# The last batch of a fused attention and mixture kernel: its epilogue as one written order of steps

**Trace summary.** One profiled execution on the slowest core, in us unless ns is written; L12 is line 12 of the kernel. 1 busy time (PEld: TensorE's weight loads), 2 busy tenths in 40 slices (PEclk: granted clock), 3 DMA queues, 4 the chain that ended last, 5 costly groups with the idle time before them and its releaser, 6 DMA issues.

```text
span 585.0 us, 11660 instructions
## 1 busy us (share of the span) xinstructions
PE 548.8 (94%) x4473; PEld 468.8 (80%) x4473; DVE 348.0 (59%) x831; ACT 259.3 (44%) x774; POOL 130.4 (22%) x131
## 2 busy tenths in 40 slices
PE   6999999999999999999999999999999999998786
PEld 5777889989766799898866799898876799996555
DVE  1677856676779513676788622576778723344561
ACT  2774743556435531545533551455543551114242
POOL 3650800021312250013221250012322060000110
PEclk9999999999999999999999999999999999999879
DMA  9732046310000115121000014221000010000002
GB/s 219 198 92 74 1 126 152 77 29 21 2 1 2 72 23 120 41 55 28 3 0 2 37 47 113 62 46 31 8 2 1 34 49 1 1 1 1 1 0 82
DMA packets 73413, 27.13 MB, mean 46 GB/s; under 512 B 68624, under 2 KB 68624, under 8 KB 73360
## 3 DMA queue, kind: packets, MB, share of 16 engines
q1 hardware_dynamic: 68848, 24.38, 16.4%
q10 hardware_dynamic: 4512, 2.02, 1.4%
HBM read 21.67 MB, written 4.72 MB: 45 GB/s over the span
## 4 chain that ended last, share of the span: by engine, by line
PE 73%; DVE 15%; ACT 7%; issue 3%; POOL 1%; DVEq 0%; POOLq 0%; ACTq 0%
PE acc L1248 32%; PE wide L1248 14%; PE turned L1417 4%; PE wide L1320 4%; PE wide L1341 3%; PE turned L1361 3%; PE turned L1374 3%; DVE xt L1080 2%; PE turned L1391 2%; PE turned L1459 2%; ACT probs L877 2%; PE turned L1281 2%; DVE probs L1054 1%; DVE nmax L1023 1%; PE wide L1305 1%
## 5 line engine op out<-in xcount | busy, mean ns | idle before, releaser
L789 POOL TENSOR_TENSOR probs<-probs,rec 96x768 f32<-96x768 f32 (+1 forms) x16 | 21.7, 1354 | 203.1 <-DVE rec L1038 203.1
L870 ACT ACTIVATE probs<-wide,nmax 96x128 f32<-96x128 f32 (+1 forms) x176 | 61.3, 368 | 8.9 <-DVE nmax L1019 8.8
L885 ACT ACTIVATE pt<-turned 128x384 f32<-128x384 f32 (+3 forms) x64 | 30.8, 480 | 72.9 <-PE turned L1374 36.7
L877 ACT ACTIVATE probs<-wide,nmax 128x128 f32<-128x128 f32 (+4 forms) x72 | 39.0, 551 | 52.2 <-DVE nmax L1023 41.5
L798 POOL TENSOR_TENSOR probs<-probs,weight 128x128 f32<-128x128 f32 (+4 forms) x36 | 26.9, 767 | 155.6 <-DVE weight L1061 155.6
L1248 PE MATMUL wide<-w_tok_hi,z_hi 128*128 128x288 f32 x216 | 47.4, 300 | 0.0
L1248 PE MATMUL wide<-w_tok_hi,z_lo 128*128 128x288 f32 x216 | 46.0, 293 | 0.0
L1248 PE MATMUL wide<-w_tok_lo,z_hi 128*128 128x288 f32 x216 | 45.9, 293 | 0.0
L1023 DVE TENSOR_REDUCE nmax<-wide 128x1 f32<-128x128 f32 (+4 forms) x72 | 32.8, 512 | 16.9 <-PE wide L1346 16.9
L1248 PE MATMUL acc<-xu_hi,w_ch_hi 128*128 128x288 f32 x128 | 39.2, 306 | 2.0 <-DVE xu_lo L1150 2.0
L815 POOL TENSOR_TENSOR z_lo<-absf,z_hi 128x512 fp32r<-128x512 f32 x20 | 26.4, 1319 | 63.8 <-ACT z_hi L933 63.8
(11 more groups left out here) (190 smaller groups left out, 1479.5 us busy)
## 6 DMA issues: line engine op xcount, KB each, us to landing
raw_q<-in_q SPq DMA_DIRECT2D x32, 128.0 KB, 2.4
out<-o_sb SPq DMA_DIRECT2D x16, 256.0 KB, 2.0
raw_k<-in_k SPq DMA_DIRECT2D x28, 128.0 KB, 2.5
raw_v<-in_v SPq DMA_DIRECT2D x64, 31.5 KB
raw_v<-in_v SPq DMA_DIRECT2D x14, 120.0 KB
raw_r<-in_moe_w_tok_r SPq DMA_DIRECT2D x1, 1152.0 KB, 6.2
stage<-in_moe_w_theta ACTq DMA_DIRECT2D x2, 512.0 KB, 9.0
raw_i<-in_moe_w_tok_i SPq DMA_DIRECT2D x1, 1024.0 KB, 7.9
```

The source lines that it names most:

```text
L789: g.tensor_tensor(pr, pr, rec[0:rows, 1, 0:nt].unsqueeze(2).broadcast_to([rows, nt, w]), ALU.mult).then_inc(s["probs_pool"], 1)
L870: e = a.activation(probs[0:rows, hh, t * P:t * P + w], wide[slot][0:rows, t * P:t * P + w], ACT.Exp, bias=nmax[0:rows, hh, t:t + 1], accum ...
L877: e = a.activation(probs[:, hh, to0:to0 + n], wide[slot][:, at0:at0 + n], ACT.Exp, bias=nmax[:, hh, j:j + 1], accum_out=sums[:, hh, j:j + 1])
L885: ins = a.activation(dst, src, ACT.Copy)
```

**Starting point.**

- time, median of 3: 584.98 us
- profiled execution, its own time: 586.84 us
- span of the profile: 585.0 us
- TensorE busy: 548.8 us (94%)
- VectorE busy: 348.0 us (59%)
- ScalarE busy: 259.3 us (44%)
- GpSimd busy: 130.4 us (22%)
- granted TensorE clock, mean: 0.991

**Computes.**

```python
# 1: x = masked attention(q, k, v), heads side by side: [4, 576, 512]
theta = x @ w_theta
y = einsum('ts,bsd->btd', w_tok_r, x * cos(theta)) + einsum('ts,bsd->btd', w_tok_i, x * sin(theta))
u = x + y
x = u + maximum(u @ w_ch, 0)                      # "channel"
# 2: mixture, E = 4 experts, head size 64
logits = x @ w_gate                               # top 2 of 4, softmax over them
for e in range(E):
    q, k, v = x @ wq[e], x @ wk[e], x @ wv[e]     # "qk" and "v"
    a = causal softmax(q @ k.T / 8)
    out += (gate of e) * (a @ v @ wo[e])          # "scores", "turn", "values", "out"
```

**Modification.** The epilogue is no longer made by attention_steps; it is one list, written out, that all engines follow. The products are the same. The first channel block is run with its second half: slices 0 to 2 of both, then slice 3 of both. The first two tiles of v are cut likewise. The fifth tile of v, and the gate of its tokens, come after the first unit's values; the rank and gate chains are emitted for tiles 0 to 3 and again for tile 4. The qk products of the second pair, evictions, turns and output tiles stand at other places of the order.

```diff
+RESULT = {"theta": 2, "v": 2, "channel": 3}
 def result(step):
-    return step[:2] if step[0] == "theta" else step
+    return step[:RESULT.get(step[0], len(step))]
+def chunks(step):
+    return step[len(result(step)):] or (0, KC)
...
-FILL_LAST = [
-    [halves("qk", 1)],
-    [halves("qk", 3)],
-    [],
-    [],
-    [[], out_of(0), out_of(1)],
-    [[], [], [], at_once(out_of(2, 3, 4))],
+
+EPILOGUE = [
+    ("channel", 0, 0, 0, 3), ("channel", 0, 1, 0, 3), ("channel", 0, 0, 3, 4), ("channel", 0, 1, 3, 4),
+    ("done", "channel", 0, 0), ("done", "channel", 0, 1), ("x2hi", 0), ("channel", 1, 0), ("x2lo", 0),
+    ("done", "channel", 1, 0), ("channel", 1, 1), ("channel", 2, 0), ("done", "channel", 1, 1), ("channel", 2, 1),
+    ("channel", 3, 0), ("x2hi", 1), ("done", "channel", 2, 0), ("done", "channel", 2, 1), ("x2hi", 2),
+    ("channel", 3, 1), ("x2lo", 1), ("done", "channel", 3, 0), ("x2lo", 2), ("done", "channel", 3, 1), ("x2hi", 3),
+    ("x2lo", 3), ("v", 0, 0, 3), ("v", 1, 0, 3), ("v", 0, 3, 4), ("v", 1, 3, 4), ("v", 2), ("v", 3), ("done", "v", 0),
+    ("done", "v", 1), ("done", "v", 2), ("done", "v", 3), ("qk", 0, 0), ("rank", 0, 4), ("done", "qk", 0, 0),
+    ("qk", 0, 1), ("qk", 2, 0), ("done", "qk", 0, 1), ("done", "qk", 2, 0), ("gexp", 0, 4), ("qk", 2, 1),
+    ("done", "qk", 2, 1), ("scores", "s3", 0, 0), ("qk", 1, 0), ("done", "qk", 1, 0), ("max", "s3", 0, 0, 0),
+    ("max", "s3", 0, 0, 1), ("qk", 1, 1), ("exp", "s3", 0, 0, 0), ("exp", "s3", 0, 0, 1), ("gate", 0, 4),
+    ("norm", "s3", 0, 0, 0), ("done", "qk", 1, 1), ("qk", 3, 0), ("norm", "s3", 0, 0, 1), ("scores", "s3", 1, 0),
+    ("max", "s3", 1, 0, 0), ("turn", "s3", 0, 0, 0), ("done", "qk", 3, 0), ("qk", 3, 1), ("turn", "s3", 0, 0, 1),
+    ("exp", "s3", 1, 0, 0), ("max", "s3", 1, 0, 1), ("done", "qk", 3, 1), ("norm", "s3", 1, 0, 0),
+    ("exp", "s3", 1, 0, 1), ("norm", "s3", 1, 0, 1), ("values", "s3", 0, 0), ("scores", "s3", 0, 1),
+    ("max", "s3", 0, 1, 0), ("turn", "s3", 1, 0, 0), ("turn", "s3", 1, 0, 1), ("max", "s3", 0, 1, 1), ("v", 4),
+    ("exp", "s3", 0, 1, 0), ("norm", "s3", 0, 1, 0), ("exp", "s3", 0, 1, 1), ("norm", "s3", 0, 1, 1),
+    ("values", "s3", 1, 0), ("scores", "s3", 1, 1), ("max", "s3", 1, 1, 0), ("turn", "s3", 0, 1, 0),
+    ("exp", "s3", 1, 1, 0), ("done", "v", 4), ("turn", "s3", 0, 1, 1), ("max", "s3", 1, 1, 1),
+    ("norm", "s3", 1, 1, 0), ("exp", "s3", 1, 1, 1), ("norm", "s3", 1, 1, 1), ("values", "s3", 0, 1), ("rank", 4, 5),
+    ("scores", "s3", 2, 0), ("turn", "s3", 1, 1, 0), ("max", "s3", 2, 0, 0), ("out", 0), ("gexp", 4, 5),
+    ("gate", 4, 5), ("max", "s3", 2, 0, 1), ("done", "out", 0), ("turn", "s3", 1, 1, 1), ("exp", "s3", 2, 0, 0),
+    ("exp", "s3", 2, 0, 1), ("out", 1), ("done", "out", 1), ("norm", "s3", 2, 0, 0), ("out", 2),
+    ("norm", "s3", 2, 0, 1), ("values", "s3", 1, 1), ("turn", "s3", 2, 0, 0), ("turn", "s3", 2, 0, 1),
+    ("values", "s3", 2, 0), ("out", 3), ("done", "out", 2), ("done", "out", 3), ("out", 4), ("done", "out", 4),
 ]
-EPILOGUE = attention_steps(
-    S3_BY_PAIR, [x for o in range(KC) for x in at_once(channel(o)) + x2(o)] + at_once(v_of(0, 1, 2, 3, 4)) + [("rank",)]
-    + at_once(halves("qk", 0)) + [("gexp",), ("gate",)] + at_once(halves("qk", 2)), FILL_LAST)
...
 # TensorE, channel and qk (v is changed alike)
-                    o, h = step[1:]
-                    slot = free("acc", 0)
+                    o, h = step[1:3]
+                    kc0, kc1 = chunks(step)
+                    if kc0 == 0:
+                        note[result(step)] = uses[0]
+                        free("acc", 0)
+                    slot = note[result(step)][0]
...
-                    for kc in range(KC):
+                    for kc in range(kc0, kc1):
...
-                    ins.then_inc(full["acc"][slot], 1)
-                    note[step] = uses[0]
+                    if kc1 == KC:
+                        ins.then_inc(full["acc"][slot], 1)
 # VectorE, rank and gate: each operation on [:, lo:hi] with lo, hi = step[1:]
```

More of the change, by code:

```diff
@@ L62 @@
 EVICTED = ("channel", "qk", "v", "theta", "out", "wtok")
+RESULT = {"theta": 2, "v": 2, "channel": 3}
 def result(step):
-    return step[:2] if step[0] == "theta" else step
+    return step[:RESULT.get(step[0], len(step))]
+def chunks(step):
+    return step[len(result(step)):] or (0, KC)
 def done(steps):
-    return [("done",) + result(x) for x in steps if x[0] in EVICTED and x[3:] in ((), (KC,))]
+    return [("done",) + result(x) for x in steps if x[0] in EVICTED and chunks(x)[1] == KC]
 def at_once(steps):
@@ L156 @@
 S3_UNITS = [("s3", g, pr) for g in range(LAST) for pr in range(E // 2)] + [("s3", LAST, 0)]
-S3_BY_PAIR = [("s3", g, pr) for pr in range(E // 2) for g in range(LAST)] + [("s3", LAST, 0)]
 def pairs_of(g, pr):
@@ L257 @@
     [v_of(4), halves("qk", 0)[:1], halves("qk", 0)[1:]],
-    [halves("qk", 2)[:1] + [("rank",)], [("gexp",)] + halves("qk", 2)[1:], halves("qk", 1)[:1] + [("gate",)]],
+    [halves("qk", 2)[:1] + [("rank", 0, NT)], [("gexp", 0, NT)] + halves("qk", 2)[1:], halves("qk", 1)[:1] + [("gate", 0, NT)]],
     [halves("qk", 1)[1:], halves("qk", 3)[:1], halves("qk", 3)[1:]],
@@ L269 @@
 BODY = [("load",)] + attention_steps(S1_UNITS + S3_UNITS, PREP[:1] + at_once(channel(0)) + PREP[1:] + x2(0), FILL) + WAVE[1:]
-FILL_LAST = [
-    [halves("qk", 1)],
-    [halves("qk", 3)],
-    [],
-    [],
-    [[], out_of(0), out_of(1)],
-    [[], [], [], at_once(out_of(2, 3, 4))],
-]
-EPILOGUE = attention_steps(
-    S3_BY_PAIR, [x for o in range(KC) for x in at_once(channel(o)) + x2(o)] + at_once(v_of(0, 1, 2, 3, 4)) + [("rank",)]
-    + at_once(halves("qk", 0)) + [("gexp",), ("gate",)] + at_once(halves("qk", 2)), FILL_LAST)
-RANK_OPS, GATE_OPS = 7, 6
+EPILOGUE = [
[4 more added lines that the diff above has]
+    ("channel", 3, 1), ("x2lo", 1), ("done", "channel", 3, 0), ("x2lo", 2), ("done", "channel", 3, 1), ("x2hi", 3),
[13 rows of a table added]
+    ("norm", "s3", 1, 1, 0), ("exp", "s3", 1, 1, 1), ("norm", "s3", 1, 1, 1), ("values", "s3", 0, 1), ("rank", 4, 5),
[4 more added lines that the diff above has]
+    ("values", "s3", 2, 0), ("out", 3), ("done", "out", 2), ("done", "out", 3), ("out", 4), ("done", "out", 4),
+]
+RANK_OPS, GATE_OPS = 7, 5
 def psum_uses(step):
@@ L297, in psum_uses @@
         return ["wide"] * 2
-    if k == "theta":
-        return ["acc"] if step[2:3] in ((), (0,)) else []
+    if k in ("theta", "channel", "v"):
+        return ["acc"] if chunks(step)[0] == 0 else []
     if k == "wave":
         return ["wide"] * 2 + ["acc"] * 2 if step[1:4] in ((0,), (0, 0), (0, 0, 0)) else []
-    return {"out": ["acc"], "products": ["turned"], "mix": ["wide"], "channel": ["acc"],
-            "qk": ["acc"], "v": ["acc"], "tail": ["turned"]}.get(k, [])
+    return {"out": ["acc"], "products": ["turned"], "mix": ["wide"],
+            "qk": ["acc"], "tail": ["turned"]}.get(k, [])
 def qk_dmas(p):
@@ L335, in events @@
         return {"zc": 1}
+    if k == "gate":
+        return {"gate": GATE_OPS + (step[2] == NT)}
     if k == "split":
@@ L341, in events @@
     return {"trig": {"sin": 1, "cos": 1}, "mix": {"uh": 1, "ul": 1},
-            "xu": {"xh": 1, "xl": 1}, "x2hi": {"x2h": 1}, "x2lo": {"x2l": 1}, "rank": {"gate": RANK_OPS},
-            "gexp": {"gate_exp": 1}, "gate": {"gate": GATE_OPS},
+            "xu": {"xh": 1, "xl": 1}, "x2hi": {"x2h": 1}, "x2lo": {"x2l": 1}, "rank": {"gate": RANK_OPS}, "gexp": {"gate_exp": 1},
             "weights": {"stored0": 16, "stored1": 16} if step == ("weights", 2) else {}}.get(k, {})
@@ L964, in emit @@
                     act.wait_ge(s["gate"], note["gexp"])
-                    a.activation(gexp[:], gexp[:], ACT.Exp).then_inc(s["gate_exp"], 1)
+                    of = gexp[:, step[1]:step[2], :]
+                    a.activation(of, of, ACT.Exp).then_inc(s["gate_exp"], 1)
                 elif kind == "piece":
@@ L1189, in emit @@
                     n = [0]
+                    lo, hi = step[1:]
+                    tiles_n = hi - lo
                     def chain(ins):
@@ L1198, in emit @@
                     wait_read(dve, "acc", note["logits"])
[L1201 to L1211, removed]
+                    of = logit[:, lo:hi, :]
+                    chain(v_.tensor_reduce(gmax[:, lo:hi], of, AX.X, ALU.max))
@@ new lines, in emit @@
+                    chain(v_.tensor_tensor(gexp[:, lo:hi, :], of,
+                                           gmax[:, lo:hi].unsqueeze(2).broadcast_to([P, tiles_n, E]), ALU.subtract))
+                    other = of.unsqueeze(2).broadcast_to([P, tiles_n, E, E])
+                    own = of.unsqueeze(3).broadcast_to([P, tiles_n, E, E])
+                    gt, eq = cmp_gt[:, lo:hi, :, :], cmp_eq[:, lo:hi, :, :]
+                    chain(v_.tensor_tensor(gt, other, own, ALU.is_gt))
+                    chain(v_.tensor_tensor(eq, other, own, ALU.is_equal))
@@ L1212, in emit @@
```

(16 more changed lines are left out.)

**Forecast.** TensorE was taken to set the time around the change, its gaps being what can be won. 2.2 + 3.8 + 2 - 1 + 2.5 = 9.5 us less gave 575.5 us, range 571.5 to 580.5.

**After the run.** Faster: a run takes 1.6% less time than it did.

The kernel after takes 575.72 us, median of 4 runs (575.45 to 575.95), against 584.96 us (584.88 to 585.02) for the kernel before: a ratio of 0.9842 with a 95% interval of 0.9826 to 0.9858, so 9.2 us less. Timed again on a chip where the kernel before took 585.94 us, it took 575.30 us, a ratio of 0.9816 (0.9796 to 0.9835).

What follows compares the result with a forecast made beforehand.

Steps and rivals of the forecast that it cites:

- The two waits in front: TensorE's waits for the first channel block's last slice (1.2 us) and first v tile (1.0 us): both go, 2.2 us.
- The two waits for the copy of k and that of the first turn: Scores' waits for k's copy (3.2 us) and first turn's 1.1 us: filling work or earlier copy wins 3.8 of 4.3.
- The remaining gaps: TensorE's other gaps from 500 to 580 us, 6.0 us: v 4 and output tiles win 2 us, new waits cost 1.
- The clock: Granted clock of 0.74 from 550 to 570 us goes or shrinks with denser TensorE: some 4 us, counted as 2.5.
- The strongest way to the other side: Epilogue units wait on the one before, five losing 2 us each, clock still falling: about 587 us; slower given 0.04.

**Why the prediction was right.**

The kernel became faster by 9.2 us mainly because TensorE, which sets the end of most of the epilogue, lost more than half of its gaps: between the channel product and the last output its idle time fell from about 12.5 to 5.3 us in the two profiles, so by 7.2 us. The rest is its clock, which no longer falls; a stretch of 10 us at 1.2 GHz went in the profiles. The forecast was 9.5 us: 7 us of gaps and 2.5 us of clock. Both mechanisms came. That the sum hit within 0.3 us is in part luck, since the clock's term was too large for the time that it was taken from, and the gaps made up for it.

- **The two waits in front, counted at 2.2 us: right in mechanism, a little large.** They went from 1.17 and 1.03 us to 0.16 and 0.23. With the cuts alone undone in the new kernel it took 577.12 us in place of 575.7 or 575.3, so they are worth 1.4 to 1.8 us.
- **The two waits for the copy of k and that of the first turn, 3.8 of 4.3 us: right in the new kernel.** There 0.64 us is left of the first, nothing of the other two. But it was no property of one move. With the k product moved into the earlier gap alone, the old kernel gained 1.2 us, and its first turn waited 2.10 us in place of 1.07, since VectorE's evictions of that filling work stood ahead of the norm. With this, the cuts and an earlier copy together it gained 1.7 us (0.5 to 2.9). So this term rests on the rest of the order, in which the evictions too stand where nobody waits behind them; which part of it is needed wasn't tried.
- **The remaining gaps, 2 us won and 1 us of new waits: right in kind, low.** In the profiles the remaining gaps fell from 6.0 to 4.3 us, 1.7 us where 1 was counted. The work moved into gaps is worth more than was counted. With the fifth tile of v put back in front the new kernel took 576.96 us, 1.7 more than the new kernel on the same chip; with the output tiles at their old places 579.30 us, 4.0 more. The second includes a fall of the clock behind the new gap, in all four runs. The first does so in one run of four only; the three at full clock took 576.81 us in the median, still 1.5 more.
- **The clock, 2.5 us: right in kind, too large here.** In the old kernel, with both long waits near 550 us filled by products that nobody reads, the clock stayed at 1.00 (in the trace, and in the mean of nine runs of 12) and the time fell by 2.0 us (ratio 0.9965, 0.9951 to 0.9979), with nothing else changed and about 4 us of work added. With only the first wait filled the clock fell behind the second, and the time was the same (ratio 0.9990, 0.9977 to 1.0003). The 4.1 us less of busy time in the two traces overstates it, because a TensorE at full clock waits for others in part of that time, which the forecast allowed for. What it didn't allow for: it read the clock off an execution of 586.84 us with a mean of 0.991, and took the gain from a time of 584.98 us. Runs as short as that had 0.997 nearly always; they are 0.8 us above the filled kernel at 1.00, and can have lost some 1.7 us to the clock and no more (an estimate, 0.3% of the span). So some 7.5 to 8.4 of the 9.2 us must be gaps (an estimate), where the forecast had 7.
- **The strongest way to the other side, units that wait for each other, did not come.** It has a core of truth: VectorE is busy for 13 to 14.5 of every 20 us from 530 to 570 now, and its part of the chain that ended last grew from about 7 to 12 us behind the first scores. Near 560 us this chain runs through its small operations. The late rank and gate of the fifth tile put 14 of them ahead of the last unit's two maxima, 7 before each, 2.7 us in all. The forecast didn't see this price. Output tiles cover it on TensorE.

One wait stood among the forecast's remaining gaps without a cause: 1.86 us labelled "issue" in the profile before, ahead of the second unit's values. It is VectorE's order. Six maxima, 2.08 us in all, stood ahead of the copy that TensorE needed; with the copy put between them alone, the wait was 0.86 us, and the time the same (ratio 0.9994, 0.9979 to 1.0010). The clock was down before it and waits came back further on, which may be why.

How the whole 9.2 us falls to single moves of the order stays open. Single moves tried in the old pattern gave 1.1 us (the cuts), 1.2 us (the k product in the earlier gap) and nothing that can be told from none (the copy between the maxima). Single moves undone in the new order cost 1.4 to 1.8 us (the cuts), 1.7 us (the late tile of v) and 4.0 us (the early output tiles). The last two weren't tried in the old pattern, and none were undone together, so these figures needn't add.

**What to carry to other kernels.**

Where one engine sets the end, list its waits one by one, put other work into each, and place that work's eviction on the other engines with the same care, since a filling product whose eviction stands ahead of a norm moves the wait instead of removing it. A few moves tried alone in the old order say little of the whole: three of them together gave 1.7 of 9.2 us here, while two others, undone in the new order, cost 1.7 and 4.0. So take parts out of the finished order as well. Closing one of two long gaps didn't bring the clock back; closing both did. To size the clock by itself, fill the gaps with products that nobody reads, ahead of the semaphore wait and not behind it. And before a term is read off a profile, hold the profiled execution's own time and mean clock against the median: here it was 1.9 us slower, at a lower clock, than the runs that the forecast was measured against.

**What the runs showed of the hardware.**

- The granted clock fell with no gap of TensorE longer than 1.41 us, after 4 us in which it was busy for 1.71 (the new kernel with the fifth tile of v put back in front). That was one run of four; in the other three the same kernel kept 1.00. It stayed up in the new kernel, with gaps up to 0.94 us. In the old kernel it fell behind gaps of 1.94 and 2.3 us, whichever of them came first unfilled. A gap of 2.10 us with dense work in front of it (the old kernel with the second pair's k product moved into an earlier gap) left it at 1.00. So the length of one gap doesn't tell whether it falls.
- A kernel whose clock falls scatters. The times of the old kernel on one chip spread over 3.7 us (584.95 to 588.69 in 23 runs) and go with the mean clock: a median of 585.0 us at 0.997, 586.9 at 0.991, 588.6 at 0.988. The kernel whose clock stays up spreads over 1.1 us in 8 runs.
- Products put into a wait of TensorE cost time or save it by where they stand: ahead of the semaphore wait 2.0 us less than the kernel before, behind it 2.1 us more.
- An operation of VectorE on 4 to 64 elements a row, in a chain in which each waits for the last, takes 0.19 to 0.27 us from start to start, of which 0.15 to 0.23 is the operation; the 7 operations of the rank took 1.7 us for four tiles and 1.4 for one.
